# Three reorderings in a float32 attention and mixture-of-experts kernel: where low weight pieces are made, when one weight matrix is asked for, and the order of the last slot

### Which function is being tuned?

```python
def reference(...):
    attn = _attn_ref(r, k, v, w, u)              # B=2, H=8, S=768, D=48: linear attention with decay
    x = attn.transpose(0, 2, 1, 3).reshape(1536, 384)
    x = _moe_ref(x, w_gate, w1, w2)              # 8 experts, all dense: out += P[:, e] * (relu(x @ w1[e]) @ w2[e])
    return _moe2_ref(x, expert_emb, tau, w1, w2) # each row goes to its one best expert
```

### What was edited?

It has three parts. GpSimd no longer makes a low piece inside pairs 3 to 7: after the last pair it makes w1's pieces 0 to 4, and all of w2's pieces (8 to 15) come in the dense block, where it made 11 to 15 before. The load of the third slot's w1 is issued right behind the second slot's rows and no longer behind the third's rows. In the last slot, the transposes of the hidden rows stand between the two halves of the outward product of the slot before, and VectorE makes the low part of these hidden rows ahead of finishing the slot before that one's output.

```diff
@@ attention, gpsimd
                 pool.tensor_tensor(blocks(k_tile), blocks(k_blk[q]), coef(coef_k, 1), ALU.mult).then_inc(s_ktile, 1)
-                if j >= 3:
-                    low_pieces(PIECES[j - 3:j - 2])
                 if j >= 2:
@@
-            low_pieces(PIECES[WPC:WPC + 3])
+            low_pieces(PIECES[0:WPC - 3])
@@ dense experts, gpsimd
-            for c, m, a, b in PIECES[WPC + 3:NP]:
+            for c, m, a, b in PIECES[WPC:NP]:
                 pool.wait_ge(s_whi0, c + 1)
@@ routed experts, sync
                             sp.wait_ge(s_w1, s - 3)
-                        load_matrix(sp, w1, KD, e, raw[1 - q][0], s_raw[1 - q][0])
+                        if not (isinstance(s, int) and s == 2):
+                            load_matrix(sp, w1, KD, e, raw[1 - q][0], s_raw[1 - q][0])
+                    if isinstance(s, int) and s == 1:
+                        load_matrix(sp, w1, KD, 2, raw[1][0], s_raw[1][0])
@@ routed experts, vector
                 more = there(s + 1)
-                if there(s - 2):
+                last = there(s - 1) and not there(s)
+                if there(s - 2) and not last:
                     finish(s - 2, q)
                 if there(s - 1):
                     hidden_lo(s - 1, 1 - q, 0)
                     hidden_lo(s - 1, 1 - q, 1)
+                if last:
+                    finish(s - 2, q)
@@ routed experts, tensor
-            def outward(s, q):
+            def outward(s, q, part=range(KF)):
-                if there(s - 2):
+                if part[0] == 0 and there(s - 2):
                     pe.wait_ge(s_yo, s - 1)
-                if there(s - 1):
+                if part[0] == 0 and there(s - 1):
                     pe.wait_ge(s_w2, s)
-                for f in range(KF):
+                for f in part:
...
-                mm.then_inc(s_acc, 1)
+                if part[-1] == KF - 1:
+                    mm.then_inc(s_acc, 1)
 
             def body(s, q):
                 if there(s):
                     hidden(s, q)
+                if there(s) and not there(s + 1):
+                    outward(s - 1, 1 - q, range(KF // 2))
+                    turn_hidden(s)
+                    outward(s - 1, 1 - q, range(KF // 2, KF))
+                    return
```

### What does the profiler show before the change?

The page is one execution under the profiler, slowest core; times in us unless marked ns, Lnnn a source line. Parts: engine busy times, 40 slices in busy tenths (PEclk is TensorE's granted clock), DMA queues, the critical chain, the costliest instruction groups (busy, mean ns, idle before and its releaser), DMA issues. The chain is left out here.

```text
span 1144.0 us, 18280 instructions
## 1 busy us (share of the span) xinstructions
PE 1121.9 (98%) x6888; PEld 1009.7 (88%) x6888; DVE 485.1 (42%) x919; ACT 440.5 (39%) x922; POOL 232.1 (20%) x239
## 2 busy tenths in 40 slices
PE   8999999999999999999999999999999998999997
PEld 7888888999989989999998999999999887999996
DVE  6896352221222221222222122222212465999995
ACT  5785223122122212212221221222123475988884
POOL 5675221022012102201210220121022220111001
PEclk9999999999999999999999999999999999999999
DMA  8421604000500410050031005003000316999991
GB/s 304 145 91 58 229 1 171 24 1 1 194 1 1 153 43 1 1 194 1 1 133 63 1 1 194 1 1 110 2 1 1 138 50 228 369 380 376 358 332 58
DMA packets 61558, 126.07 MB, mean 110 GB/s; under 512 B 3097, under 2 KB 45886, under 8 KB 61488
## 3 DMA queue, kind: packets, MB, share of 16 engines
q1 hardware_dynamic: 59504, 120.30, 29.8%
q0 software_dynamic: 1984, 4.75, 1.1%
HBM read 101.03 MB, written 25.39 MB: 111 GB/s over the span
## 5 line engine op out<-in xcount | busy, mean ns | idle before, releaser
L930 DVE SCALAR_TENSOR_TENSOR h_lo<-hid,h_hi 128x512 fp32r<-128x512 f32 x168 | 116.1, 691 | 496.5 <-ACT h_hi L765 496.2
L765 ACT ACTIVATE h_hi<-hid 128x512 fp32r<-128x512 f32 x168 | 100.5, 598 | 543.4 <-PE hid L1110 543.4
L708 POOL TENSOR_TENSOR w_lo<-raw,w_hi 128x384 fp32r<-128x384 f32 x128 | 129.7, 1014 | 655.9 <-ACT w_hi L748 655.9
L1123 PE MATMUL acc<-w_hi,h_hi 128*128 128x384 f32 x736 | 250.0, 340 | 0.8 <-DVE x_tok L968 0.8
L1123 PE MATMUL acc<-w_hi,h_lo 128*128 128x384 f32 x736 | 249.2, 339 | 0.0
L1123 PE MATMUL acc<-w_lo,h_hi 128*128 128x384 f32 x736 | 248.6, 338 | 0.0
L1110 PE MATMUL hid<-x_hi,w_hi 128*128 128x512 f32 x576 | 227.5, 395 | 0.9 <-DVE x_lo L882 0.5
L1110 PE MATMUL hid<-x_hi,w_lo 128*128 128x512 f32 x576 | 227.0, 394 | 0.0
L1110 PE MATMUL hid<-x_lo,w_hi 128*128 128x512 f32 x576 | 226.6, 393 | 0.0
L1123 PEld LDWEIGHTS acc<-w_hi,h_hi 128*128 128x128 f32 x736 | 138.1, 188 | 9.1 <-issue 1.5
L1123 PEld LDWEIGHTS acc<-w_lo,h_hi 128*128 128x128 f32 x736 | 138.1, 188 | 8.4
(11 more groups left out here) (265 smaller groups left out, 1323.9 us busy)
## 6 DMA issues: line engine op xcount, KB each, us to landing
raw<-in_moe_w SPq DMA_DIRECT2D x54, 1536.0 KB, 9.0
rows<-filler SPq DMA_DIRECT2D x8, 2328.0 KB, 17.4
m_x<-rows SPq DMA_DIRECT2D x19, 194.0 KB, 4.9
w_pad<-in_w SPq DMA_DIRECT2D x8, 396.5 KB, 3.7
k_ch<-in_k SPq DMA_DIRECT2D x8, 384.0 KB, 3.4
r_ch<-in_r SPq DMA_DIRECT2D x8, 384.0 KB, 4.5
v_sb<-in_v SPq DMA_DIRECT2D x8, 288.0 KB, 4.9
out_y<-m_y,m_token POOLq DMA_INDIRECT x19, 6.8
```

Of the source, the lines that this page charges most:

```text
L708: pool.tensor_tensor(lo[q][m][:, a:b], raw[m][:, a:b], hi[q][m][:, a:b].bitcast(F32), ALU.subtract).then_inc(s_wlo, 1)
L765: act.activation(h_hi[st % HB][:, :], hid[st % HB][:, :], ACT.Relu).then_inc(s_hhi, 1)
L930: dve.scalar_tensor_tensor(h_lo[st % HB][:, :], hid[st % HB][:, :], 0.0, h_hi[st % HB][:, :].bitcast(F32), ALU.max, ALU.subtract).then_inc ...
L1123: mm = pe.matmul(acc[j][:, 0:DM], a[st % HB][:, j * P:(j + 1) * P], b[q][1][:, f * DM:(f + 1) * DM], start=(f == 0 and x == 0), stop=(f == ...
```

### What were the times without the change?

| what | value |
|---|---|
| median of 3 runs | 1144.65 us (1144.47 to 1145.11) |
| the profiled execution | 1145.73 us, span 1144.0 us |
| PE busy | 1121.9 us (98%) |
| DVE busy | 485.1 us (42%) |
| ACT busy | 440.5 us (39%) |
| POOL busy | 232.1 us (20%) |
| attention, dense layer, routed layer | until about 103 us, until about 950 us, until the end |

### What was expected?

TensorE was taken as the limit nearly everywhere, so only its waits could be won, with VectorE closing the loop in the pairs. Terms -2.3 + 0.3 - 1.0 - 1.2 = -4.2 us gave 1140.4 us, range 1138.9 to 1142.6.

### Faster or slower?

The edit hardly moved the run time (-0.24%).

Over 15 runs of each, the median went from 1144.87 to 1142.20 us: ratio 0.9976, 95% interval 0.9969 to 0.9983, 2.7 us less. The ratios here are of executions at the usual clock alone (one of the kernel before, at 1192.99 us and a lower clock, is left out), so they are not quite the quotients of the medians. The profiled execution of the changed kernel took 1143.07 us with a span of 1141.3 us, against 1145.73 and 1144.0 us before; the two spans differ by the same 2.7 us, so their traces can be compared stretch by stretch.

What follows compares the result with a forecast made beforehand.

Steps and rivals of the forecast that it cites:

- GpSimd's piece doubles VectorE's receiver product; without it TensorE gets its waits back, 2.3 us: Pairs 3 to 6: GpSimd's pieces stand before four of TensorE's six waits for k_tile; without them, about 2.3 us less.
- The later load of the next expert costs 0.3 us in the dense layer: Dense block: eight pieces, not five; load asked for 2.9 us later, ScalarE copies the third gate line late; 0.3 us added.
- The third slot's w1 comes earlier, the wait of 1.06 us goes, 1.0 us won: Third slot: w1's load goes out about 2 us sooner and TensorE's 1.06 us wait goes; -1.0 us in the sum.
- the late rows: Third slot: its rows, now behind 1.5 MB of weights, land late; a lesser loss, given no size.
- The last slot's chain is hidden, 1.2 us: Last slot: half an outward product, 2.1 us, hides TensorE's 1.1 us wait for the hidden rows' low part; -1.2 us.

### Why the prediction came out as it did

The change made the kernel 2.7 us faster (1144.87 to 1142.20 us); 4.2 us and 1140.4 us were forecast, with a range up to 1142.6 us that the measured time only just keeps. The main cause of the gain is twofold: 1.7 us come from attention, where GpSimd no longer works in SBUF beside a VectorE product, and 1.2 us from the last slot, where a chain over ScalarE and VectorE is hidden. Two of the four terms held nearly, one was sized too large, and one failed. Of the 1.5 us that were forecast and did not come, about 1.0 us is the early load's and 0.6 us the pairs'; the dense layer cost some 0.2 us less than forecast.

- **GpSimd's piece doubles VectorE's receiver product; without it TensorE gets its waits back, 2.3 us.** The mechanism held: all eight receiver products now take 0.95 us, where four took 1.8 and one 1.41. With the pieces moved alone the kernel had a ratio of 0.9985, and its trace is 1.7 us shorter between pair 3 and the dense layer. The size was off: a pair takes 10.52 us on average instead of 10.94, 0.42 us less, where 0.58 us a pair was counted. TensorE works almost without a gap now, still waiting 0.2 us for k_tile in every second pair, and VectorE now waits up to 0.7 us for TensorE's output where it waited 0.23. A wait of the limiting engine is an upper bound for the gain. Who waits for whom now points to a second loop, through TensorE itself, that stood only 0.4 us a pair behind; no run isolates it.
- **The later load of the next expert costs 0.3 us in the dense layer.** The delay was as forecast: ScalarE's first high piece came 14.38 us after the layer's first matmul instead of 11.38, and ScalarE waited 4.36 us for it instead of 1.41. But it copied the three gate lines just in time. TensorE lost nothing there that the trace shows (from the first matmul of the layer to its first outward product 17.35 us, before 17.30).
- **The third slot's w1 comes earlier, the wait of 1.06 us goes, 1.0 us won.** This is the step that failed. The wait went, but with the early load alone the kernel took 1145.10 us against 1145.83, ratio 0.9996 with 1 inside its interval, and the full change took the same time with it as without it (1142.51 and 1142.23 us). Two things took the gain away. First, "asked for sooner" was taken for "there sooner": the load that left 2.2 us earlier (954.28 instead of 956.49 us) reached ScalarE only 0.56 us earlier (963.01 instead of 963.57). In each of the three kernels in which TensorE waited for this w1, its product started 5.49 us after that copy; by that w1 was ready for it at about 968.50 us, an estimate, and about half of the wait would have stayed. No run isolates why the load came so late; the DMA share was 1.01 in 958 to 960 us, and 0.93 already in the kernel before. Second, the third slot's rows now stood behind 1.5 MB of weights and landed 7.5 us after their request instead of 2.5; TensorE waited 0.96 us for them, and this took the other half too. The prediction named the late rows, but as a lesser loss outside its sum. The Trainium skill ("DMA: Bandwidth & Descriptors", "Two DMAs through the same engine are not ordered") says that within one queue of one engine descriptors start in order; by that, rows asked for behind weights wait for them, and the landing times agree.
- **The last slot's chain is hidden, 1.2 us.** It held: 16.47 us from the start of the last hidden product to the last store became 15.25, and with the new order added to the moved pieces the kernel took 1142.23 instead of 1143.75 us.

The end of the last slot, as the chain of waits had it before and has it after (start us, us, what):

```profile
1131.04 0.45 PE m_hturn L1660 x4
1131.49 0.02 issue
1131.51 0.61 ACT m_hhi L1508
1132.12 0.02 issue
1132.14 0.70 DVE m_hlo L1565
1132.84 0.14 issue
1132.98 4.44 PE m_acc L1673 x24
```

```profile
1125.41 2.10 PE m_acc L1677 x12
1127.51 0.87 PE m_hturn L1664 x8
1128.39 4.57 PE m_acc L1677 x26
```

Before, ScalarE and VectorE stand between the transposes and the product that needs them. After, half of the other slot's outward product (12 matmuls, 2.1 us) fills that place, and both engines have left the chain.

What was not foreseen at all is the clock in the second slot. TensorE is idle for 1.22 us ahead of that slot's hidden product, after two shorter gaps, and in some executions it then got half its clock for about 3 us, which made the product 1.55 us longer. Most of this is hidden again, as the third slot would have had to wait for its w1 or its rows anyway: with GpSimd's piece kept in the pair behind its r_tile product, and w1 asked for late, the dip came and the third slot then did not wait at all. From the second slot's hidden product to the fourth's, the profiles with w1 asked for late took 20.28, 20.44 and 20.64 us at full clock and 20.75 us with the dip; those with it asked for early took 20.39 us at full clock and 20.69 to 20.76 us with the dip. So the dip costs 0.1 to 0.5 us, and the early load wins nothing that can be seen at either clock.

The dip occurred in four of eight profiles, with and without the early load. All three profiles of the full change and of the full change with a buffer more had it, and the one of the kernel before had not; but five other executions of the kernel before had a mean granted clock of 0.996 or 0.997 too, as the profiles with the dip had (0.997), against 0.999 in the profiles without it. So it is likely a matter of the execution and not of the change; this is not shown.

A buffer of their own for the third slot's rows, asked for ahead of w1, took the wait for the rows away but did not bring the 1 us either: 1142.14 us, ratio 0.9967 (0.9954 to 0.9980), with the dip in its profile. Its w1 was ready for TensorE at about 966.62 us (961.13 and the 5.49 us from above). TensorE's product started at 966.82 us; 1.54 us earlier, without the dip, it would have had to wait some 1.3 us for w1: an estimate. What would bring the 1 us stays open.

### What carries over to other kernels?

- When a load is moved up in a queue, look at when it will land and not only at when it leaves (2.2 us sooner out was 0.56 us sooner there), and at what now stands behind it: 1.5 MB of weights ahead of 0.19 MB of rows turned a wait of 1.06 us into one of 0.96 us.
- Beside a GpSimd instruction on SBUF, VectorE lost nothing here where one of its inputs was in PSUM, as in these scans; where VectorE has a product of two SBUF tensors, or a small scaling from SBUF to SBUF, find GpSimd another place, and check which other instruction that one pushes.
- The wait of the limiting engine bounds what is won, and the next loop may be close behind: of 0.58 us a pair, 0.42 us came.

### What did the runs show of the hardware?

The stretched VectorE instructions look held, not slowed. GpSimd's piece and the receiver product in the kernel before, in pairs 3 and 6:

```profile
46.36 1.00 POOL L179 TENSOR_TENSOR w_lo<-raw,w_hi 128x384 fp32r<-128x384 f32 x1
...
79.19 1.00 POOL L179 TENSOR_TENSOR w_lo<-raw,w_hi 128x384 fp32r<-128x384 f32 x1
```

```profile
46.76 1.41 DVE L351 TENSOR_TENSOR kr_blk<-r_ch,pre 128x768 f32<-128x768 f32 x1
...
79.20 1.80 DVE L351 TENSOR_TENSOR kr_blk<-r_ch,pre 128x768 f32<-128x768 f32 x1
```

The product began 0.40 us into the piece in one case and with it in the other, and ended 0.81 us after the piece's end in both (48.17 after 47.36, 81.00 after 80.19); alone it takes 0.95 us. It looks as if VectorE stood still until GpSimd was done. The tot product shows the same with 24 elements a partition: 0.17 us alone, and 0.52 us in the kernel before, where it ended at 76.01 us and GpSimd's cur_v product at 75.96. The Trainium skill ("GPSIMD Engine Reference", Specifications) says that the two engines contend in SBUF when VectorE has two SBUF inputs or is in a 2-port mode, and "Trainium Architecture — The Big Picture" (What this means for kernel authors) calls it an exclusive lock and not a split of bandwidth; the traces agree with both, with the numbers above. VectorE's products with one input in PSUM took 1.01 or 1.02 us a pair of two in the kernel before, beside GpSimd's k_tile product and beside its cur_v product alike (no row has them alone). Its scans, whose second input is in PSUM, took 1.85 us with GpSimd idle (the first pair's, at 5.91 us) and 1.85 us beside the r_tile product, and those that stood beside the moved piece kept their 1.82 us.

The clock of TensorE fell from 1.00 to 0.50 (2.4 to 1.2 GHz) within a microsecond of a product's start, and came back some 3 us later. Before that product TensorE had worked only in part (1.20 of 2.00 us in 954 to 956 us of the changed kernel): between the first slot's hidden product and the second's it ran only eleven transposes, with gaps between them, over 3.5 us. This alone does not tell when the clock falls: the stretch was 3.5 to 3.8 us long in the four profiles with the dip and in the four without it. The time does not tell it surely either. With the piece moved within the pair, executions with a mean granted clock of 0.997 took 1144.98 to 1145.18 us and those with 0.999 took 1143.69 to 1144.32 us; in the full change the two groups overlap, 1142.60 to 1143.07 us and 1140.23 to 1142.98 us.
